# Where a prefetch is split and who issues the row stores: three moves in a fused attention, MLP and expert kernel

## The edit

Three things move; the amount of work stays the same.

1. The first expert's eight chunks, split before in the positions (1, 9) to (2, 11) as (pass, unit), two each at the first three, take one position each: four in the first pass, one at (1, 1), three at (1, 9) to (1, 11). DVE waits ahead of the passes for the stores of held rows that its new writes could overtake in memory.
2. In each pair of chunks the small part of the last product (A22) runs ahead of the large one; the users of the results are reordered with it.
3. In pass 2 the four row stores of pass 1's result are divided: SP issues blocks 0 and 1, ACT blocks 2 and 3, and ACT does so after unit 7 in place of unit 8.

```diff
-FIRST_CHUNKS = {(1, 9): (0, 1), (1, 10): (2, 3), (1, 11): (4, 5), (2, 10): (6,), (2, 11): (7,)}
+FIRST_CHUNKS = {(0, 5): 0, (0, 7): 1, (0, 9): 2, (0, 11): 3, (1, 1): 4, (1, 9): 5, (1, 10): 6, (1, 11): 7}
...
             def store_ends(u):
                 for z, r in ((0, R11), (1, R21)):
+                    sp.wait_ge(hid_b_ready, result(u, r))
+                    store(2, 2 * u + z, h_b[z])
                     sp.wait_ge(pair_hid, result(u, r))
                     store(0, 2 * u + z, (h_own, hid)[z])
-                    sp.wait_ge(hid_b_ready, result(u, r))
-                    store(2, 2 * u + z, h_b[z])
...
             for i in range(NF1, HELD):
                 load_h(i)
+            sp.wait_ge(rows_ready, (NG - 1) * GTT)
+            for b in range(2):
+                sp.dma_start(*block_store(NG - 2, b)).then_inc(x2_stored[b], 16)
...
+                for i in range(MIXES):
+                    first = i in (A11, S1, A12)
+                    pe.wait_ge(mixl_ready, mixed(u, i))
+                    if i in turn:
+                        pe.wait_ge(turnl_ready, turn[i] + 1)
+                    for part in (small, large) if i == A22 else (large, small):
+                        part(i, first)
...
             def split_mix(u, i):
                 if u > 1:
-                    act.wait_ge(prod_b_ready, late_product(u - 1, i))
+                    if i == A22:
+                        act.wait_ge(prod_ready, product(u - 1, A22, 1))
+                    else:
+                        act.wait_ge(prod_b_ready, late_product(u - 1, i))
...
                 sigmoid_late(u, R11)
+                sigmoid_late(u, R21)
                 sigmoid(u, R21)
                 more(A22)
-                sigmoid_late(u, R21)
...
-                if g and f == 8:
+                if g and f == (8, 7)[g - 1]:
                     store_logits(g - 1)
-                    for b in range(NB):
+                    for b in range((0, 2)[g - 1], NB):
                         store_blocks(g - 1, b)
-                for c in FIRST_CHUNKS.get((g, f), ()):
-                    split_first_expert(c)
+                if (g, f) in FIRST_CHUNKS:
+                    split_first_expert(FIRST_CHUNKS[g, f])
...
                 finish_late(u, R11)
+                finish_late(u, R21)
                 gated(u, R21)
                 hidden(u, R21)
-                finish_late(u, R21)
...
+            for z in range(2):
+                dve.wait_ge(held_stored[z], NF1 // 2 * 16)
```

More of the change, by code:

```diff
@@ L390, in logit_rows, with block_store @@
             return x2_rows[fin * GT:(fin + 1) * GT, DM:].rearrange("(t p) e -> p t e", p=P)
+        def block_store(fin, b):
+            return (x2_rows[fin * GT:(fin + 1) * GT, b * P:(b + 1) * P].rearrange("(q i) c -> i q c", i=BLOCK),
+                    x2[b * BLOCK:(b + 1) * BLOCK, :].rearrange("i (q c) -> i q c", c=P))
         def slots(v):
@@ L1085, in products, with large @@
                 turn = {S1: T1, S2: T2, S3: T3, A22: T4}
[L1086 to L1090, removed]
+                def large(i, first):
                     for n in range(2):
@@ L1114, in products, with small @@
                         last.then_inc(prod_ready, 1)
+                def small(i, first):
                     if i in turn:
@@ L1621, in store_blocks @@
                 act.wait_ge(rows_ready, fin * GTT + GTT)
-                act.dma_start(x2_rows[fin * GT:(fin + 1) * GT, b * P:(b + 1) * P].rearrange("(q i) c -> i q c", i=BLOCK),
-                              x2[b * BLOCK:(b + 1) * BLOCK, :].rearrange("i (q c) -> i q c", c=P)
-                              ).then_inc(x2_stored[b], 16)
+                act.dma_start(*block_store(fin, b)).then_inc(x2_stored[b], 16)
             def store_logits(fin):
```

## The computation

```python
attn = attention(q, k, v, lam)                # 2 x 8 heads x 768 x 64
x = attn as rows                              # 1536 tokens x 512
g, val = x @ moe_w_gate, x @ moe_w_val        # 512 -> 1536
x = (g * sigmoid(g) * val) @ moe_w_out        # 1536 -> 512
logits = x @ moe2_w_gate                      # 8 experts
idx = argmax(logits); gate = softmax(logits)[idx]
for e in range(8):
    xe = x[idx == e]
    out[idx == e] = gate * (maximum(xe @ w1[e], 0) @ w2[e])   # 512 -> 1024 -> 512
```

## The kernel as it stood

| | before |
|---|---|
| median of 3 runs | 537.16 us (534.8 to 537.49) |
| profiled execution, own time | 535.87 us |
| its span | 533.9 us |
| PE busy | 514.1 us (96%) |
| DVE, ACT, POOL busy | 357.7, 241.4, 77.4 us |
| granted TensorE clock, mean of the span | 0.988 |

### Its profile

How to read it: one execution, slowest core, us unless ns; L and a number is a source line. 1 busy time by engine, 2 the same in 40 slices (tenths; PEclk the granted TensorE clock), 3 DMA queues, 4 the chain that set the end, 5 groups by cost and what they waited for, 6 DMA issues and landing times.

```text
span 533.9 us, 9069 instructions
## 1 busy us (share of the span) xinstructions
PE 514.1 (96%) x3379; PEld 445.2 (83%) x3379; DVE 357.7 (67%) x625; ACT 241.4 (45%) x430; POOL 77.4 (14%) x90
## 2 busy tenths in 40 slices
PE   8999999999999999999998598999999999999995
PEld 8998888888888888878786376787999989999994
DVE  7889875876858584863464475275788787886820
ACT  4763437353544444343214313157565564655511
POOL 5764100000000001000001100032330311301001
PEclk9999999999999999999999799899999999999999
DMA  8993412141222422376346626449999989987011
GB/s 297 359 331 123 139 41 99 40 158 39 85 95 99 139 98 80 138 248 206 98 98 195 196 90 130 206 120 298 244 352 319 290 292 272 282 282 220 1 28 36
DMA packets 42139, 91.63 MB, mean 172 GB/s; under 512 B 8054, under 2 KB 18294, under 8 KB 38510
## 3 DMA queue, kind: packets, MB, share of 16 engines
q1 hardware_dynamic: 33102, 77.61, 43.6%
q0 software_dynamic: 3712, 11.30, 7.3%
q10 hardware_dynamic: 5280, 2.13, 2.1%
HBM read 72.29 MB, written 19.63 MB: 172 GB/s over the span
## 4 chain that ended last, share of the span: by engine, by line
PE 86%; DMA 4%; DVE 3%; issue 2%; ACT 2%; ACTq 1%; POOL 0%; POOLq 0%; DVEq 0%
PE bank L1110 16%; PE bank L1319 14%; PE bank L1058 13%; PE bank L1329 12%; PE bank L1134 8%; PE bank L1033 6%; PE bank L953 2%; DMA stages<-expert_w 2%; PE bank L1233 2%; PE bank L1252 2%; PE bank L991 2%; PE bank L964 2%; PE bank L999 1%; PE bank L1360 1%; ACTq L1622 1%
## 5 line engine op out<-in xcount | busy, mean ns | idle before, releaser
L1790 DVE TENSOR_TENSOR ewl<-stages,ewh 128x1024 fp32r<-128x1024 f32 x50 | 60.9, 1224 | 25.1 <-ACT ewh L1405 25.1
L1058 PE MATMUL bank<-gvh,xh 128*128 128x512 f32 x144 | 58.6, 407 | 9.2 <-ACT x2f L1405 6.0
L1329 PE MATMUL bank<-ewh,eh 128*128 128x512 f32 x192 | 59.5, 391 | 0.0
L1405 ACT ACTIVATE ewh<-stages 128x1024 fp32r<-128x1024 f32 x50 | 52.3, 1052 | 12.7 <-DMA stages<-expert_w 12.7
L1058 PE MATMUL bank<-gvl,xh 128*128 128x512 f32 x144 | 57.3, 398 | 0.0
L1405 ACT ACTIVATE gvh<-stages 128x512 fp32r<-128x512 f32 (+1 forms) x42 | 26.6, 638 | 53.6 <-PE bank L1058 44.0
L1790 DVE TENSOR_TENSOR gvl<-stages,gvh 128x512 fp32r<-128x512 f32 x41 | 28.1, 688 | 28.0 <-ACT gvh L1405 27.9
L1058 PEld LDWEIGHTS bank<-gvh,xh 128*128 128x128 f32 x144 | 27.8, 193 | 18.1 <-DVE gvl L1790 8.8
L1735 ACT ACTIVATE eh<-bank 128x240 fp32r<-128x240 f32 x48 | 17.9, 372 | 52.7 <-PE bank L1319 52.5
L785 POOL DMA_DIRECT2D stages<-expert_w x8 | 4.6, 571 | 243.0 <-DVE more_mixl L1790 146.1
L1329 PE MATMUL bank<-ewl,eh 128*128 128x512 f32 x96 | 37.9, 395 | 0.0
(11 more groups left out here) (294 smaller groups left out, 1169.3 us busy)
## 6 DMA issues: line engine op xcount, KB each, us to landing
stages<-expert_w SPq DMA_DIRECT2D x21, 1024.0 KB, 8.9
stages<-attn_in SPq DMA_DIRECT2D x18, 512.0 KB, 6.8
stages<-held SPq DMA_DIRECT2D x36, 256.0 KB, 2.8
stage<-expert_w SPq DMA_DIRECT2D x7, 1024.0 KB, 9.2
stages<-mlp_w SPq DMA_DIRECT2D x11, 512.0 KB, 4.0
stages<-expert_w POOLq DMA_DIRECT2D x8, 512.0 KB, 4.9
stage<-attn_in SPq DMA_DIRECT2D x6, 512.0 KB, 6.8
held<-c SPq DMA_DIRECT2D x12, 256.0 KB, 2.0
```

The costliest lines, as they stand in the source:

```text
L1058: last = mm(bank[:, d, :], (w_high, w_low)[w](f)[:, d * P:(d + 1) * P], h_split(i, x), start=(f == 0 and n == 0), stop=True, skip_group_ch ...
L1329: last = mm(bank[:, Y_BANK + t, 0:DM], (ehh, ehl)[z][f % 2][:, t * P:(t + 1) * P], expert_bufs(par)[w][:, f, KD * P:], start=(f == 0 and n ...
L1405: return nc.scalar.activation(dst, src, ACT.Copy)
L1790: V.tensor_tensor(dst, src, high.bitcast(F32), ALU.subtract).then_inc(inc, 1)
```

## On the chip

Faster: a run takes 3.0% less time than it did.

The kernel after took 520.38 us (median of 4 runs, 519.95 to 521.75) against 536.79 us before (4 runs, 534.8 to 537.49): a ratio of 0.970, with a 95% interval of 0.967 to 0.974. That is 16.4 us faster. The profiled spans are 533.9 and 518.6 us, 15.3 us apart, and PE's busy share rose from 96% to 98%.

A forecast was written before the change was run, and what follows sets the result against it. PE was taken as the limit in the output product, about 2.73 us per unit of 12 matmuls, except where made to wait. Savings of 10.1 + 3 + 1.2 = 14.3 us, less 1 us, gave 524 us, range 519.5 to 530.

The forecast's parts named there:

- the whole boundary cost goes: At the boundary of passes 1 and 2, PE's waits of 6.0 and 2.0 us and 2.1 of slow matmuls go: 10.1 us.
- 1.2 us for the half that the small product finishes: After the last pair, PE's 1.2 us wait for h_b goes, since the small product put first lets DVE finish that half earlier.
- The step on the gathered rows: In pass 2, about 2 us of PE's 2.2 us wait for gathered rows go, and 1 us of slow matmuls behind it.
- the 1 us taken away: Deduction from the 14.3 us sum for waits that remain while the last three chunks follow each other in consecutive units.
- The rival's slower loads: First pass: 2 MB more chunk loads cost about 8 us; if ACT stalls and PE starves, about 544 us; slower: 0.06.

## Afterwards

### Why the prediction was right

The prediction was 524 us with a range of 519.5 to 530, on a sum of three waits of TensorE (PE) less 1 us; 520.38 us were measured, against 536.79 before. All three waits went, and nothing came back elsewhere.

**The main cause is the first expert's weights, which ScalarE met before they had landed.** ScalarE (ACT) runs its program in order. In the kernel before, it took the first expert's chunks two per unit at the end of the second pass, and a chunk's load may start only when the chunk two before it has been split; four splits waited 12.7 us in all for landing (the prediction had named one chunk, 6.07 us from its issue to its landing). The copies that free TensorE's banks stood behind them, so TensorE waited 8.0 us at the boundary of the passes, and then ran 12 matmuls in 4.85 us, where 2.73 is usual, at first at a granted clock of 0.50. With the chunks moved and nothing else the kernel took 525.42 us, 10.5 less than before. With the chunks at their old positions but six of the loads left out it took 524.53 us, with the same six splits and the same store issue on ScalarE ahead of the boundary: the landing was the cause, not the splitting work.

**The sum, term by term.** The step "the whole boundary cost goes" (8.0 us of waits and 2.1 of slow matmuls) was put at 10.1 us; between the same two products, one unit into the second pass and one into the third, the two traces differ by 10.39. The step "1.2 us for the half that the small product finishes" gave 1.05; that order alone took 534.53 us against 535.46, a difference at the edge of its interval, though the wait is gone from the trace. The step on the gathered rows was put at about 3 us and gave 3.88: 2.2 of wait, 1.0 of slow matmuls behind it (9.26 us to 8.22), and 0.63 from the four transposes that the gather feeds, which took 1.10 us after the wait and take 0.47 now. The prediction had not counted those transposes, and had let a little of the wait stand. With only the row stores of the second pass divided between two engines and put one unit earlier, the kernel took 532.56 us against 535.94.

**The step that was off** is the 1 us taken away for waits that the last three chunks, still in consecutive units, would leave. In the kernel after, ScalarE does wait for one of them, 4.48 us (start us, us, what; in brackets the idle time before it and its releaser):

```profile
287.89 1.06 ACT L1420 ACTIVATE ewh<-stages 128x1024 fp32r<-128x1024 f32 x1 [4.48 <-DMA stages<-expert_w]
288.86 1.14 ACT L1420 ACTIVATE gvh<-stages 128x512 fp32r<-128x512 f32 x2
...
291.55 0.60 ACT L1420 ACTIVATE x2f<-bank 128x512 f32<-128x512 f32 x1
```

It cost TensorE nothing. ScalarE copies a unit when TensorE is done with the unit four before it, so it is at most three units ahead, and a unit takes TensorE 2.73 us: 8.2 us together. Its own work is paid from that lead as well. With the six loads left out, six splits and 3.8 us of store issue left it 3.4 us in which it waited for TensorE; 12.7 us of landing waits were far more than that. In the kernel after, with three splits in these units, the wait of 4.48 us still left it 0.58 and 0.94 us of waiting for TensorE. The landing waits alone do not decide it: with the four row stores of the first pass given to another engine they were 10.4 us, and TensorE still waited 5.1. The sum without that deduction is 14.3 us, and the traces differ by 15.3; of the 16.4 us between the medians the rest is smaller than the spread of the runs before (534.8 to 537.49).

**The rival's slower loads came, and cost TensorE nothing.** The way to the other side was that the first pass, with the DMA engines 0.75 busy in 15 us of it, could not take the chunks as well, so that TensorE would starve there. Over the whole pass they were busier by a quarter, 0.63 before and 0.79 after. The DMA tables of the first pass (225 to 262 us) show, in the last column, the median time of a load from issue to landing. Before:

```profile
stages<-held SPq DMA_DIRECT2D x17, 256.0 KB, 2.7
stages<-mlp_w SPq DMA_DIRECT2D x7, 256.0 KB, 3.0
```

After:

```profile
stages<-held SPq DMA_DIRECT2D x17, 256.0 KB, 4.3
stages<-expert_w POOLq DMA_DIRECT2D x5, 512.0 KB, 5.8
stages<-mlp_w SPq DMA_DIRECT2D x7, 256.0 KB, 4.2
```

The loads of hidden rows (`held`) took half as long again, and with the chunks moved alone they took 4.1 us too. The loads of the pass's weights (`mlp_w`) took 4.2 us also with the order of the last product changed alone, with no chunk beside them, so it is not shown that the chunks slowed those. ScalarE's waits for these weights came to 8.0 us against 3.9 before (5.0 with the chunks alone, 5.8 with the order alone). TensorE has no wait in that pass: ScalarE's lead took them up. The Trainium skill, page "DMA: Bandwidth & Descriptors", section "Issuing engines are not separate DMA queues", says that transfers begun by different engines run on the same 16 engines and interleave; this case's trace agrees, by the 2.7 us of the hidden rows' loads that became 4.3 when another engine's loads ran beside them.

**Was the store issue the cause?** The chain of waits before led through the four row stores that ScalarE issued in 3.92 us just ahead of the chunks. With those four alone given to another engine the kernel took 533.92 us against 535.94, and TensorE's boundary wait fell from 8.0 to 5.1 us: they delayed the first chunk and so the row of loads behind it, but most of the wait stayed. In two other runs that changed nothing at that boundary the wait was 7.3 and 6.7 us, so a part of the fall may be the spread between executions.

What stays open is whether the parts help one another. Alone they gave ratios of 0.980, 0.995 and 0.9988, a product of 0.974, against 0.970 (0.967 to 0.974) together; the intervals of the single runs, half a per cent for the chunks, don't part the two. It also stays open whether the chunks were late by their own latency or by the other loads in flight, and whether the gather needed the row stores divided or only one unit earlier.

### What to carry to other kernels

An engine that works in program order and meets a transfer that has not landed holds back all that stands behind it, here the copies that free the accumulators: put such a piece of work where its load is surely done, and compare the landing waits in one stretch with what the engine's lead leaves beside its own work there (here 3.4 us were left, against 12.7 us of waits). A longer load or a wait of an engine that is ahead costs nothing as long as it fits into that (here 4.48 us with half the splits). A wait of TensorE can be paid for again in a slower clock behind it: 8.0 us of waits cost 2.1 us more and 2.2 us cost 1.0, while behind the 1.2 us for a half of the hidden rows the clock was 1.00 and nothing was added. So count the matmuls after a wait at their own durations.

### What was not expected of the hardware

Four row stores of 256 KB each kept ScalarE's queue 3.92 us (3.62 in pass 2), but the two that were left to it in pass 2 kept it 0.93 us, and the other two kept SP 0.85 us at the same time; so the third and fourth cost more than the first two, 0.51, 0.50, 1.20 and 1.60 us one after the other in the chain before. The four of the first pass, given to SP, kept it 3.52 us. The Trainium skill, page "Perfetto Trace Analysis", section "DMA Optimizations", says that spreading transfers over the engines that can issue them may help where the bottleneck is the generation of descriptors and not the transfer itself. Here the kernel with two stores on each of two engines, and one unit earlier, was 3.4 us faster by the medians; how much of that the division gave, no run shows. Loads of hidden rows, 256 KB each, slowed from 2.7 to 4.3 us while the mean rate in the first pass rose from 202 to 270 GB/s.
